# VectorE's multiplies and splits of a span's last pair moved between the next span's first sums, and GpSimd's differences tied to later products

**Trace summary.** One profiled execution on the slowest core, in us unless ns is written; L12 is line 12 of the kernel. 1 busy time (PEld: TensorE's weight loads), 2 busy tenths in 40 slices (PEclk: granted clock), 3 DMA queues, 4 the chain that ended last, 5 costly groups with the idle time before them and its releaser, 6 DMA issues.

```text
span 1719.1 us, 26345 instructions
## 1 busy us (share of the span) xinstructions
PE 1689.7 (98%) x10248; PEld 1478.7 (86%) x10248; DVE 851.5 (50%) x1368; ACT 504.2 (29%) x885; POOL 315.0 (18%) x244
## 2 busy tenths in 40 slices
PE   7999999999999999999999999999999999999999
PEld 6888888888888888888899989989989998998998
DVE  6455465655655554544343454444455435335444
ACT  4432332323332323323322232232232232223222
POOL 4343223223221220001220040040031014003000
PEclk9999999999999999999999999999999999999999
DMA  9033333322323230001384455455446444543540
GB/s 355 32 114 135 111 120 103 140 92 98 113 98 134 99 118 24 24 0 61 128 330 178 146 192 207 148 190 208 148 161 223 147 164 171 201 171 128 208 171 37
DMA packets 42095, 241.84 MB, mean 141 GB/s; under 512 B 4032, under 2 KB 4032, under 8 KB 30656
## 3 DMA queue, kind: packets, MB, share of 16 engines
q1 hardware_dynamic: 41472, 240.14, 38.6%
q10 hardware_dynamic: 576, 1.05, 0.2%
HBM read 193.99 MB, written 47.19 MB: 140 GB/s over the span
## 4 chain that ended last, share of the span: by engine, by line
PE 95%; DVE 2%; issue 1%; ACT 0%; DMA 0%; DVEq 0%; SPq 0%; ACTq 0%
PE banks L743 62%; PE banks L830 30%; PE banks L724 1%; PE banks L704 1%; PE banks L711 1%; DVE value L613 1%; DVE a_ring L618 1%; DMA qk_in<-in_qk 0%; PE banks L765 0%; DVE u L607 0%; ACT a_ring L463 0%; ACT x_hi L504 0%; DVE rowsum_eps L557 0%; ACT stage L490 0%; ACT weights L372 0%
## 5 line engine op out<-in xcount | busy, mean ns | idle before, releaser
L830 PE MATMUL banks<-x_op,ring 128*128 128x384 f32 x3024 | 546.4, 338 | 14.6 <-DVE u L607 14.0
L830 PEld LDWEIGHTS banks<-x_op,ring 128*128 128x128 f32 x3024 | 533.9, 190 | 23.1 <-POOL x_op L365 12.5
L743 PE MATMUL banks<-act_hi,weights 128*128 128x512 f32 x1152 | 358.3, 392 | 0.0
L743 PE MATMUL banks<-x_hi,weights 128*128 128x512 f32 x1136 | 354.7, 393 | 0.7 <-DVE act L593 0.7
L743 PE MATMUL banks<-wo,a_ring 128*128 128x512 f32 x1296 | 308.0, 391 | 0.0
L743 PEld LDWEIGHTS banks<-wo,a_ring 128*128 128x128 f32 x1296 | 242.3, 188 | 48.0
L743 PEld LDWEIGHTS banks<-act_hi,weights 128*128 128x128 f32 x1152 | 213.9, 188 | 43.2
L743 PEld LDWEIGHTS banks<-x_hi,weights 128*128 128x128 f32 x1136 | 210.1, 188 | 45.6 <-DVE act L593 0.9
L607 DVE TENSOR_TENSOR u<-first_product,banks 128x384 f32<-128x384 f32 x144 | 79.7, 554 | 330.9 <-PE banks L830 330.2
L743 PE MATMUL banks<-act_lo,weights 128*128 128x512 f32 x576 | 224.6, 390 | 0.0
L743 PE MATMUL banks<-x_lo,weights 128*128 128x512 f32 x568 | 221.6, 390 | 0.0
(11 more groups left out here) (63 smaller groups left out, 1043.7 us busy)
## 6 DMA issues: line engine op xcount, KB each, us to landing
ring<-gv_scratch SPq DMA_DIRECT2D x72, 1792.0 KB, 7.3
gv_scratch<-prep_parts SPq DMA_DIRECT2D x24, 896.0 KB, 4.3
qk_in<-in_qk SPq DMA_DIRECT2D x36, 512.0 KB, 5.2
y_scratch<-stage SPq DMA_DIRECT2D x9, 1024.0 KB, 5.0
y_in<-y_scratch SPq DMA_DIRECT2D x6, 1536.0 KB, 6.9
raw<-in_w SPq DMA_DIRECT2D x16, 512.0 KB, 12.8
v_rows<-in_v SPq DMA_DIRECT2D x32, 256.0 KB, 2.7
out<-z_rows SPq DMA_DIRECT2D x5, 1536.0 KB, 11.2
```

Source lines behind the costliest of these rows:

```text
L743: last = nc.tensor.matmul(dst, stationary, moving, start=start and j == 0, stop=stop and j == 2)
L830: last = nc.tensor.matmul(dst, w_parts[:, a, :], x_parts[:, b, :], start=BEGINS[j] and k == 0 and i == 0, stop=k == KH - 1 and i == 2, ski ...
```

**Timings so far.**

| what | value |
|---|---|
| time, median of 3 runs (lowest to highest) | 1723.55 us (1722.45 to 1723.75) |
| the profiled execution: its time, its span | 1721.1 us, 1719.1 us |
| busy share of the span | PE 98%, PEld 86%, DVE 50%, ACT 29%, POOL 18% |
| granted TensorE clock, mean | 0.996 |
| a sum that reads a product (DVE, 128x384), mean | 554 ns |
| a split (DVE `a_ring`, 128x384), shortest / median / longest | 545 / 551 / 2201 ns |
| six output parts (18 matmuls 128x512) | 4.28 us |
| seven products with no wait (42 matmuls 128x384) | 7.47 us |
| a matmul 128x384, shortest / median / longest | 331 / 334 / 682 ns |

**Reference program.**

```python
def _moe_ref(x, w_in, w_out):
    h = x @ w_in
    g = np.where(h > 0.0, h, alpha * (np.exp(np.minimum(h, 0.0)) - 1.0))
    return (g @ w_out).astype(np.float32)

def _moe2_ref(x, w_gate, w_val, w_out):        # x: 4608 x 512, d_ff = 1536
    gate = 1.0 / (1.0 + np.exp(-(x @ w_gate)))
    val = x @ w_val
    return (gate * val @ w_out).astype(np.float32)

def reference(**kwargs):
    attn_out = _attn_ref(**attn_kwargs)
    x = attn_out.transpose(0, 2, 1, 3).reshape(B * S, H * D)
    x = _moe_ref(x=x, **moe_kwargs)
    return _moe2_ref(x=x, **moe2_kwargs)
```

**Change tried.** VectorE's work for the last pair of every span but the last (three multiplies, splits 0 and 1) is no longer done at the pair's end. It stands in the next span's pair 0: split 0 after the sum of product 1, multiplies 1, 2 and 3 after the sums of products 3, 4 and 5, split 1 after the sum of product 6. ScalarE's roundings 1 to 3 of that pair stand between the sigmoids of the next pair 0. GpSimd's first two differences for the next span wait for the eighth product of pair 1, the other two for that of pair 2.

```diff
--- before.py
+++ after.py
@@ -353,10 +353,15 @@
                 b11, b12 = y_in[:, 0:KH, 0:HS], y_in[:, 0:KH, HS:]
                 b21, b22 = y_in[:, KH:, 0:HS], y_in[:, KH:, HS:]
                 t1, t2, t3, t4 = (t_sum[:, i, :, :] for i in range(4))
+
                 pool.wait_ge(y_loaded, 16 * (span + 1))
+                if span > 0:
+                    pool.wait_ge(product_done, 2 * NOPS * (FP * (span - 1) + 1) + NOPS + 1)
                 nc.gpsimd.tensor_tensor(t1, b12, b11, ALU.subtract).then_inc(t_ready, 1)
                 nc.gpsimd.tensor_tensor(t3, b22, b12, ALU.subtract).then_inc(t_ready, 1)
                 pool.wait_ge(t_ready, 4 * span + 1)
+                if span > 0:
+                    pool.wait_ge(product_done, 2 * NOPS * (FP * (span - 1) + 2) + NOPS + 1)
                 nc.gpsimd.tensor_tensor(t2, b22, t1, ALU.subtract).then_inc(t_ready, 1)
                 pool.wait_ge(t_ready, 4 * span + 3)
                 nc.gpsimd.tensor_tensor(t4, b21, t2, ALU.subtract).then_inc(t_ready, 1)
@@ -476,13 +481,15 @@
                     n = FP * span + p
                     new_ops = p == FP - 1 and not last
                     copy_first_product(n, 0)
-                    if not (first and p == 0):
-                        round_a(n - 1, (p - 1) % FP, 2)
+                    if p > 0:
+                        round_a(n - 1, p - 1, 2)
                     act.wait_ge(product_done, 2 * NOPS * n + 3)
                     nc.scalar.activation(gates[:, 0, :], product(2), ACT.Sigmoid).then_inc(act_read, 1)
-                    if not (first and p == 0):
-                        round_a(n - 1, (p - 1) % FP, 3)
+                    if p > 0:
+                        round_a(n - 1, p - 1, 3)
                     for i in range(1, 4):
+                        if p == 0 and not first:
+                            round_a(n - 1, FP - 1, i)
                         gate(n, i)
                     if first and p == 0:
                         act.wait_ge(y_done, FB1 * TILES)
@@ -495,7 +502,8 @@
                             act.wait_ge(product_done, 2 * NOPS * n + NOPS + j + 1)
                             round_op(span + 1, j)
                     round_a(n, p, 0)
-                    round_a(n, p, 1)
+                    if p < FP - 1 or last:
+                        round_a(n, p, 1)
                     if p == 0 and not first:
                         evacuate_z(span - 1)
 
@@ -626,23 +634,40 @@
                     dve.wait_ge(z_stored, 16 * span)
                 nc.vector.tensor_copy(z_rows[:, g, :], bank[g][:, :]).then_inc(z_evac_dve, 1)
 
-            def moe2_span(span, first=False):
+            def moe2_span(span, first=False, last=False):
+
+
                 for p in range(FP):
                     n = FP * span + p
                     evacuating = p == 1 and not first
+                    late = p == 0 and not first
                     dve.wait_ge(act_read, 3 * n + ACT_READ[0])
                     add_product(u2[:, :], first_product, n, 1)
                     if evacuating:
                         evacuate_z(span - 1, 3)
+                    if late:
+                        split_a(n - 1, FP - 1, 0)
                     add_product(u3[:, :], first_product, n, 3)
                     if evacuating:
                         evacuate_z(span - 1, 4)
+                    if late:
+                        multiply(n - 1, 1)
+                    if late:
+                        dve.wait_ge(a_done, 3 * (n - 1) + 1)
                     dve.wait_ge(dve_read, 11 * n + DVE_READ[3])
                     add_product(gates[:, 1, :], u3, n, 4)
                     if evacuating:
                         evacuate_z(span - 1, 5)
+                    if late:
+                        multiply(n - 1, 2)
+                        dve.wait_ge(a_done, 3 * (n - 1) + 2)
                     add_product(gates[:, 2, :], first_product, n, 5)
+                    if late:
+                        multiply(n - 1, 3)
+                        dve.wait_ge(a_done, 3 * (n - 1) + 3)
                     add_product(gates[:, 3, :], u2, n, 6)
+                    if late:
+                        split_a(n - 1, FP - 1, 1)
                     if first and p == 0:
                         dve.wait_ge(y_done, FB1 * TILES)
                         for kt in range(KT // 2, KT):
@@ -659,11 +684,12 @@
                     add_product(value[:, 1, :], u3, n, 11)
                     add_product(value[:, 2, :], first_product, n, 12)
                     add_product(value[:, 3, :], u2, n, 13)
-                    multiply(n, 1)
-                    split_a(n, p, 0)
-                    multiply(n, 2)
-                    multiply(n, 3)
-                    split_a(n, p, 1)
+                    if p < FP - 1 or last:
+                        multiply(n, 1)
+                        split_a(n, p, 0)
+                        multiply(n, 2)
+                        multiply(n, 3)
+                        split_a(n, p, 1)
 
             def split_first_x(g):
                 dve.wait_ge(x_hi_ready, g + 1)
@@ -683,8 +709,9 @@
                 moe1_tile(tile)
             moe1_tile(TILES - 1, last=True)
             moe2_span(0, first=True)
-            with dve.Fori(1, SPANS) as span:
+            with dve.Fori(1, SPANS - 1) as span:
                 moe2_span(span)
+            moe2_span(SPANS - 1, last=True)
             split_a(FP * SPANS - 1, FP - 1, 2)
             split_a(FP * SPANS - 1, FP - 1, 3)
             dve.wait_ge(z_stored, 16 * (SPANS - 1))
```

**Outcome.** The kernel now needs 1.2% less time.

| kernel | time, median (lowest to highest) | ratio to before, 95% interval |
|---|---|---|
| before, same chip | 1723.0 us (1720.13 to 1723.75) | |
| after | 1700.87 us (1700.63 to 1701.42) | 0.988, 0.9867 to 0.9893 |

The medians lie 22.1 us apart; the ratio says 1.2%. In the later experiments the kernel before had medians of 1720.4 to 1721.1 us, so the gain is 20 to 22 us. The first fence is the waits view of TensorE after the change, all its lines for the product phase (name: us in total, times, longest). It answers to the earlier trace rows.

A forecast was written before the change was run, and what follows sets the result against it. The prediction took TensorE to bound the kernel around the change, its one large product-phase wait being for VectorE's sums. 1723.55 - 21.0 + 2.0 = 1704.5 us, between 1700 and 1712 us; faster 0.93.

The forecast's parts named there:

- What is taken away: TensorE's five waits on VectorE's sums at span passages, 14.0 us, plus lost clock, 7.0 us: 21.0 us to be saved.
- the window means: TensorE's granted clock after some waits: 0.94, 0.91 and 0.96 over 30, 40 and 40 us, read as 7.0 us lost.
- What is added: Late split and multiplies between VectorE's sums at each passage: 0.4 us of new waiting allowed, 2.0 us in all.
- GpSimd's later differences: GpSimd's differences, moved away from VectorE's last two splits, were taken to be off the path: no term.
- The way to slower: GpSimd's subtractions catch first split and multiply, about 2.15 us each; sums of products 3, 4 late: 1740 us; slower 0.03.
- The base: Time of the whole kernel before the change, 1723.55 us, from which the forecast subtracted 21.0 and added 2.0 us.

**Why the prediction was right.**

It forecast 1704.5 us, between 1700 and 1712; the measured time is 1700.87 us against 1723.0 on the same chip. The mechanism held, and two of its sizes were off. The main cause of the gain: in the kernel before, VectorE stood at a span's end with five multiplies and splits ahead of the sum that frees TensorE's bank, and four of them took 1.9 to 2.2 us each, not 0.55, because GpSimd subtracted in the same microseconds. TensorE waited 2.8 us at each of the five passages from one span of tokens to the next and ran some of the next products at a reduced clock. With the old order kept and only GpSimd's subtractions narrowed to a sixth of their columns, the kernel took 1699.8 us and none of the five waits was left; with the new order and three extra GpSimd subtractions put beside the multiplies, it went up from 1700.9 to 1712.4 us.

- **What is taken away: 14.0 us of waits and 7.0 us of clock, 21.0 us.** Right in sum, in part by luck: the errors of its parts cancel. The waits went to zero, the clock to 1.00. Counted from start to start of the products, the five passages cost 21.35 us: about 3.1 us each for a wait of 2.8 and the new start, 15.5 in all, and 5.8 for the clock; the window means, rounded to hundredths, had put 7.0 on the clock and nothing on the new start. The last span of the changed kernel is about 0.4 us slower than before, and for that there was no term either.
- **What is added: 0.4 us at each passage, 2.0 in all.** Too much: 0.70 us in all, 0.08 to 0.18 each. The first split did meet GpSimd's last subtraction and took 1.47 us, 0.92 above its normal 0.55, where up to 1.3 was allowed; the bank still came free in time. The multiplies fit between the sums at 0.55 us.
- **GpSimd's later differences: no term.** Right. Without them the kernel took 1700.91 us; alone, added to the kernel before, they gave 1719.9 against 1721.1 us, a ratio of 0.9994 (0.9984 to 1.0004). They shorten two splits that nothing waits for.
- **The way to slower: GpSimd catching the multiplies between the sums, 1740 us.** The mechanism is real and the price was too high: with three extra GpSimd subtractions put beside them the multiplies took 1.4 to 1.6 us, not 2.15, TensorE waited twice in each passage, 0.6 to 1.2 us (for a sum, and longer for a split that the output parts need, which the prediction did not name), the clock stayed at 1.0, and the time was 1712.4 us. In the change as made GpSimd is done before the first multiply.
- **The 3.6 us by which the forecast was high.** Two terms make them up, nearly. The base gives 2.4: the clock loss was read in an execution of 1721.1 us and subtracted from a median of 1723.55 us, although the loss differs from one execution to the next (single runs of the kernel before lie between 1718.2 and 1724.4 us, with a mean clock of 0.998 to 0.994; those of the change lie between 1700.4 and 1701.4 us). The allowance of 2.0 us for new waiting, of which 0.7 came, gives 1.3. With both put right the sum is 1721.1 - 21.0 + 0.7 = 1700.8 us.

That VectorE and GpSimd exclude each other is shown by starts as well. In one passage of a variant in which four of the five operations stayed at the pair's end, a multiply that began 0.04 us before GpSimd's next subtraction took 0.55 us; in another, one that began 0.03 us after it took 2.24 us, about a subtraction of 1.85 us and its own time. GpSimd's subtractions take 2.15 us apiece when VectorE's fall between them and 1.81 when none do (6.46 and 5.44 us for three). The Trainium skill states this in "SBUF — State Buffer", section "Who interferes with whom": a VectorE instruction with two SBUF inputs contends with a GpSimd instruction that reads SBUF, and whichever comes first keeps the other out for its whole length; one with at most one SBUF input, outside VectorE's two-port modes, does not contend. The traces agree on both halves, the second by the sums with one input in PSUM, which stay at 0.55 us beside GpSimd in every kernel.

**What to carry to other kernels.**

Where one engine's operation takes a multiple of its normal time only at one place, look for the other engine that runs then: here 0.55 us became about 2.15 us beside GpSimd, and the busy share of 50% hid it. Put the operations that are not hit (here those with an operand in PSUM) and that free the bottleneck's buffers first, and slip the others one by one into the slack between them; what counts is the deadline of each buffer, since with three operations ahead of it the kernel took 1701.3 us, with none 1700.9, with four 1708.4 and with five 1721. When a granted clock below 1 is part of the gain, forecast from the execution in which it was read, not from a median of others.

**What the runs showed of the hardware that was not expected.**

- A start decides a collision: 0.03 us made a multiply 2.24 us long instead of 0.55, and with it a passage's wait 2.31 us instead of 0.73. Such a kernel's time hangs on an offset no one chose.
- The clock was not lost in proportion to the waits. None of the 19 waits of 0.6 to 1.7 us read at the passages of three variants (four, five and ten of them) was followed by a fall; of the eleven of 2.3 to 2.8 us in three traces, nine were (the 24 matmuls behind them took 5.7 to 7.3 us in place of 4.4 to 4.5). The two that were not, in the kernel before, cost 3.1 us each; the others of that trace cost 4.5 to 5.95 us. Why the two were spared was not found out; with GpSimd's differences alone moved, five waits of 2.8 us were all followed by a fall. In the 12 us that hold the worst passage's wait and start shortly before it, the granted clock is 0.80, a mean of its two levels, 1.2 and 2.4 GHz (windows view of before: the stretch and its length, then the busy us and instructions of PE, PEld, DVE, ACT and POOL, the clock, the DMA share, GB/s):

```profile
1421.00:1433.00 12.00, 9.18 (x40) 8.55 (x39) 8.30 (x6) 1.81 (x4) 6.87 (x4) 0.80 0.60 226
```

- In the last span, which the change writes out after VectorE's loop, seven products and six output parts take 11.47 us in place of 11.43, 0.4 us in all. The runs show what it goes with: the first span, which VectorE's program writes out in every kernel, has 11.47 us before the change too, and in the last span every variant with VectorE's loop cut short has 11.47 us, while the two that keep the old loop have 11.43. Whether VectorE's written-out program itself slows TensorE, and how, no run here tells.
